# One block's convolution summed and turned on TensorE, its loads in order of first use, and the other blocks' softmax moved one period later

**Profiler page.** The page is one execution under the profiler, slowest core; times in us unless marked ns, Lnnn a source line. Parts: engine busy times, 40 slices in busy tenths (PEclk is TensorE's granted clock), DMA queues, the critical chain, the costliest instruction groups (busy, mean ns, idle before and its releaser), DMA issues.

```text
span 1244.7 us, 26500 instructions
## 1 busy us (share of the span) xinstructions
PE 1207.3 (97%) x10700; PEld 1042.1 (84%) x10700; DVE 880.5 (71%) x1353; ACT 650.6 (52%) x1176; POOL 57.1 (5%) x43
## 2 busy tenths in 40 slices
PE   5679999999999999999999999999999999999998
PEld 4458998989889898888989888898988889888877
DVE  7588677686867768677686867768686776864555
ACT  2554655545455464655545465554545546454554
POOL 6450100000000000000000000000000000000000
PEclk9899999999999999999999999999999999999999
DMA  5340101010010100001010010101001010000000
GB/s 167 83 120 2 34 1 45 2 46 1 1 45 2 45 1 18 28 2 45 1 46 1 2 45 1 46 1 45 1 1 46 1 45 1 14 1 1 14 8 20
DMA packets 11766, 32.00 MB, mean 26 GB/s; under 512 B 1048, under 2 KB 5784, under 8 KB 11544
## 3 DMA queue, kind: packets, MB, share of 16 engines
q1 hardware_dynamic: 11672, 30.53, 7.6%
HBM read 24.24 MB, written 6.29 MB: 25 GB/s over the span
## 4 chain that ended last, share of the span: by engine, by line
PE 92%; DVE 4%; ACT 2%; DMA 1%; issue 1%; POOL 0%; SPq 0%; ACTq 0%; DVEq 0%; POOLq 0%
PE up_bank L830 34%; PE acc L845 23%; PE up_bank L836 17%; PE acc L852 16%; DVE hid_lo L701 1%; DMA stage<-in_moe_w_val_dram 1%; DMA window<-in_x_dram 1%; DVE prod_even L588 1%; DVE prod_odd L588 0%; DVE sum_even L592 0%; ACT hidden L439 0%; DVE hidden L693 0%; PE acc L1148 0%; PE acc L1182 0%; DVE sum_odd L592 0%
## 5 line engine op out<-in xcount | busy, mean ns | idle before, releaser
L830 PE MATMUL up_bank<-in_hi,up_hi 64*128 64x512 f32 x1280 | 354.6, 398 | 20.3 <-DVE hidden L693 13.9
L830 PE MATMUL up_bank<-in_lo,up_hi 64*128 64x512 f32 x1280 | 348.0, 388 | 0.0
L830 PE MATMUL up_bank<-in_hi,up_lo 64*128 64x512 f32 x1280 | 347.9, 388 | 0.0
L845 PE MATMUL acc<-hid_hi,dn_hi 64*128 64x512 f32 x872 | 337.4, 387 | 0.0
L852 PE MATMUL acc<-hid_hi,dn_tail 64*128 64x512 f32 x872 | 337.2, 387 | 0.1
L845 PE MATMUL acc<-hid_lo,dn_hi 64*128 64x512 f32 x872 | 337.0, 386 | 0.0
L852 PE MATMUL acc<-hid_lo,dn_tail 64*128 64x512 f32 x872 | 337.0, 386 | 0.0
L845 PE MATMUL acc<-hid_hi,dn_lo 64*128 64x512 f32 x872 | 336.7, 386 | 0.0
L696 DVE SCALAR_TENSOR_TENSOR hidden<-hidden,up_bank 128x512 f32<-128x512 f32 x256 | 176.1, 688 | 196.7 <-ACT hidden L441 196.2
L701 DVE TENSOR_TENSOR hid_lo<-hidden,hid_hi 128x512 fp32r<-128x512 f32 x448 | 312.7, 698 | 1.2
L441 ACT ACTIVATE hidden<-up_bank,half_col 128x512 f32<-128x512 f32 x256 | 176.5, 690 | 226.2 <-DVE hid_lo L701 213.6
(11 more groups left out here) (101 smaller groups left out, 1463.5 us busy)
## 6 DMA issues: line engine op xcount, KB each, us to landing
window<-in_x_dram SPq DMA_DIRECT2D x14, 960.0 KB
out_dram<-out_rows SPq DMA_DIRECT2D x16, 384.0 KB, 2.3
stage<-in_moe_w_out_dram SPq DMA_DIRECT2D x7, 384.0 KB, 3.5
window<-in_x_dram SPq DMA_DIRECT2D x4, 472.5 KB
taps<-in_weight_gen_dram SPq DMA_DIRECT2D x1, 1568.0 KB, 12.4
stage<-in_moe_w_in_dram SPq DMA_DIRECT2D x4, 256.0 KB, 2.8
stage<-in_moe_w_gate_dram SPq DMA_DIRECT2D x3, 256.0 KB, 2.6
stage<-in_moe_w_val_dram SPq DMA_DIRECT2D x3, 256.0 KB, 8.2
```

Source lines behind the costliest of these rows:

```text
L830: return nc.tensor.matmul(dst[:, :], w[lane[half], col:col + P], a[lane[half], :], start=first and product == 0, stop=False)
L845: return nc.tensor.matmul(acc[y][0], w[lane[half], k, :], a[lane[half], n % RING, :], start=half == LOW and product == 0 and k == 0, stop= ...
```

**Old kernel.**

| what | value |
|---|---|
| median of 3 runs (lowest to highest) | 1245.95 us (1245.57 to 1246.41) |
| the profiled execution, its own time | 1246.55 us |
| its span, first to last instruction | 1244.7 us |
| TensorE / VectorE / ScalarE / GpSimd busy | 97% / 71% / 52% / 5% |
| mean granted TensorE clock | 0.997 |
| moved by DMA | 32.00 MB |
| first useful matmul | 33.89 us after the span's start |

**Computes.**

```python
out = einsum('bshk,bskhg->bshg', softmax(weight_gen), seven_last_rows_of_x)
g = out @ w_gate                     # 192 -> 1536
h = (silu(g) * (out @ w_val)) @ w_out        # 1536 -> 192
m = h @ w_in                         # 192 -> 2048
return (m * clip(m + 3, 0, 6) / 6) @ w2_out  # 2048 -> 192
```

**Patch.**

- **Loads.** The softmax weights of block 0 alone come first, on ScalarE's queue. SyncE's queue first loads the four own rows of block 0's window on all 128 partitions (384 KB), then the six rows before them (two transfers of 63 partitions). The first seven weight pieces have buffers of their own (three more buffers are borrowed), and pieces are ordered by first use. The window of block 1 is loaded after block 0's last product, the other blocks' softmax weights after the pieces of layer 1.
- **Block 0's convolution.** VectorE writes the normalised weights to a bank of PSUM and makes all seven products, the newest row first, in four buffers. No sums: TensorE turns each product with 16 matmuls of 64 x 64 against the identity, which accumulate in PSUM (plain matmuls, not in transpose mode). Between products stands one unused pair (`keep_warm(1)`). GpSimd's share is gone. Before it, 16 unused pairs of 128 columns on the identity replace the 66 pairs of 512.
- **Blocks 1 and 2's softmax** is done ahead of block 0's last product; Silu's table is loaded ahead of the first Silu by an extra small activation.
- **The rest of the softmax** goes to period 1: maxima and shifts (416 heads in four parts) in the slots of tiles 18 to 21, two exponentials at tiles 22 and 24.
- **First up tiles.** Tiles 0 and 1 start with the hi x hi products as soon as the high part is there; the tails come last (`first_up_tiles`).
- **Splits.** One weight piece per tile: pieces 7 to 15 at tiles 0 to 8 of period 0, pieces 16 to 23 at tiles 0 to 7 of period 1.

```diff
-WARM_SLOTS = 66
-EXP_TILES = (3, 6)
+EARLY = 3
+WARM_SLOTS = 16
...
+    pieces = up_pieces_1(0) + up_pieces_1(1) + [down_piece(1, w1_out, 0)]
+    OWN = len(pieces)
+    for c in range(2, C1):
+        pieces += up_pieces_1(c) + [down_piece(1, w1_out, c - 1)]
...
+    turns = [(0, n) for n in range(PIECES1 + STAGES - OWN)] + [(1, n) for n in range(N1)]
+    splits_at = {turn: q for q, turn in zip(range(OWN, PIECES), turns)}
...
+            load_window0()
+            for q in range(3):
                 load_piece(q)
+            sp.dma_start(taps[:, TAPS:EARLY * TAPS], taps_by_p[:, TAPS:EARLY * TAPS]).then_inc(s_taps_next, 16)
+            for q in range(3, OWN + 2):
+                load_piece(q)
+            sp.wait_ge(s_product0, K)
+            load_window1()
+            for q in range(OWN + 2, PIECES1):
+                load_piece(q)
+            sp.dma_start(taps[:, EARLY * TAPS:], taps_by_p[:, EARLY * TAPS:]).then_inc(s_taps_rest, 16)
...
+                product(w_psum, K - 1, first_products[0]).then_inc(s_product0, 1)
+                dve.wait_ge(s_halo0, B * 16)
                 dve.wait_ge(s_halo_zero, 2)
...
+                for k in range(1, K):
+                    if k == K - 1:
+                        shift_early()
+                    wait(dve, s_turned0, k - len(first_products) + 1)
+                    product(w_psum, k - 1, first_products[k % len(first_products)]).then_inc(s_product0, 1)
...
+                if fixed(i, 0):
+                    k = n if n < LAG else LAG + 2 * (n - LAG) + slot
...
+                if fixed(i, 1) and N1 + 6 <= n < N1 + 6 + HALF:
+                    if (n, slot) == (N1 + 6, 0):
+                        dve.wait_ge(s_taps_rest, 16)
+                    part = 2 * (n - N1 - 6) + slot
+                    shift_max(rest[part], rest[part + 1])
+                elif fixed(i, 1) and N1 + 6 + HALF <= n < N1 + 6 + PARTS:
+                    part = 2 * (n - N1 - 6 - HALF) + slot
+                    dve.wait_ge(s_tap_max, 3 + part)
+                    shift_sub(rest[part], rest[part + 1]).then_inc(s_shifted, 1)
...
+            def turn_products0():
+
+
+                for k in range(K):
+                    pe.wait_ge(s_product0, k + 1)
+                    rows = first_products[k % len(first_products)][:, :].rearrange("p (t d) -> p t d", t=STEPS)
+                    for t in range(STEPS):
+                        for half in (LOW, HIGH):
+                            nc.tensor.matmul(input_banks(0)[:, half, t * TAIL:(t + 1) * TAIL],
+                                             rows[lane[half], t, 0:P], ident[lane[half], lane[half]],
+                                             start=k == 0 and t == 0,
+                                             stop=k == K - 1 and t == STEPS - 1)
...
+                    if k < K - 1:
+                        mm.then_inc(s_turned0, 1)
+                        keep_warm(1)
+                mm.then_inc(s_in_cols, 1)
...
+            def first_up_tiles():
+
+                for product, s, value in ((0, s_w_hi, 2), (2, s_in1_lo, 1), (1, s_w_lo, 2)):
+                    if product == 0:
+                        pe.wait_ge(s_in1_hi, 1)
+                    pe.wait_ge(s, value)
+                    for at in (0, 1):
+                        y, (x, x_col), (z, z_col), _ = operands(at)
+                        up_main(LOW, x, y, x_col, product, first=True)
+                        mm = up_main(HIGH, z, y, z_col, product, first=True)
```

More of the change, by code:

```diff
@@ L75, in swiglu_hardswish_kernel, with up_pieces_1 @@
     HALF = PARTS // 2
-    rest = [2 * HEADS + part * (TPP * H - 2 * HEADS) // PARTS for part in range(PARTS + 1)]
-    pieces = []
-    for c in range(C1):
-        pieces += [("main", 1, w_gate, c * CW, c * CW), ("main", 1, w_val, c * CW, F1 + c * CW),
-                   ("tail", 1, None, c * CW, c * CW), ("down", 1, w1_out, c * CHUNK, c * CHUNK)]
-    PER1 = len(pieces) // C1
+    rest = [EARLY * HEADS + part * (TPP * H - EARLY * HEADS) // PARTS for part in range(PARTS + 1)]
+    def up_pieces_1(c):
+        return [("main", 1, w_gate, c * CW, c * CW), ("main", 1, w_val, c * CW, F1 + c * CW),
+                ("tail", 1, None, c * CW, c * CW)]
@@ L88, in swiglu_hardswish_kernel, with place_of @@
     PIECES = len(pieces)
-    PER2 = (PIECES - C1 * PER1) // C2
-    turns = [(0, n) for n in range(N1 - 2) if n not in EXP_TILES for _ in range(2)]
-    turns += [(1, n) for n in range(N1 - (PIECES - PER1 - len(turns)), N1)]
-    splits_at = {}
-    for q, turn in zip(range(PER1, PIECES), turns):
-        splits_at.setdefault(turn, []).append(q)
+    def place_of(kind, y, c):
+        return max(q for q, piece in enumerate(pieces) if piece[0] == kind and piece[1] == y
+                   and piece[3] // (CHUNK if kind == "down" else CW) == c)
@@ L99, in swiglu_hardswish_kernel @@
     loads = [2 if piece[0] == "tail" else 1 for piece in pieces]
-    landed = [16 * sum(loads[r] for r in range(q % STAGES, q + 1, STAGES)) for q in range(PIECES)]
+    landed = [16 * sum(loads[r] for r in range(q + 1) if buffer_of[r] == buffer_of[q]) for q in range(PIECES)]
+    freed_by = [max([r + 1 for r in range(q) if buffer_of[r] == buffer_of[q]], default=0) for q in range(PIECES)]
     with ExitStack() as ctx:
@@ L403, in _ @@
                 last.then_inc(s_w_lo, 1)
-                if q == PER1 - 1:
-                    for part in range(HALF):
-                        pool.wait_ge(s_tap_max, 3 + part)
-                        shift_on(nc.gpsimd, rest[part], rest[part + 1]).then_inc(s_share, 1)
         @block.scalar
@@ L414, in weight_hi @@
                 kind, y, _, _, at = pieces[q]
-                buf = stage[q % STAGES]
-                act.wait_ge(s_stage[q % STAGES], landed[q])
+                buf = piece_buf[buffer_of[q]]
+                act.wait_ge(s_stage[buffer_of[q]], landed[q])
                 if kind == "main":
@@ L460, in input1_hi, with input1_tail_hi0 @@
                 nc.scalar.copy(by_half(inp[1]["hi"][:, :]), main_cols(banks)).then_inc(s_in1_hi, 1)
+            def input1_tail_hi0():
+                for half in halves:
+                    last = nc.scalar.copy(by_half(inp[1]["tail_hi"][half, :]), tails0())
+                last.then_inc(s_in1_hi, 1)
             def input1_tail_hi(b, par):
@@ new lines, in first_up_tiles @@
+            def first_up_tiles():
[7 more added lines that the diff above has]
+                        mm = up_main(HIGH, z, y, z_col, product, first=True)
+                        if product == 1:
+                            mm.then_inc(s_halves, 1)
+                for at in (0, 1):
+                    pe.wait_ge(s_halves, at + 1)
+                    for k in range(3):
+                        low_up(at, k)
+                        high_up(at, k)
+                pe.wait_ge(s_in1_lo, 2)
+                pe.wait_ge(s_w_lo, up_piece[1, 0])
+                for at in (0, 1):
+                    for k in range(3, 6):
+                        low_up(at, k)
+                        high_up(at, k)
@@ L1244, in last_period @@
                     down_alone(i, n, first=n == TILES - LAG, last=n == TILES - 1)
-            pe.wait_ge(s_w_hi, 1)
-            for r in range(WARM_SLOTS):
-                for half in (LOW, HIGH):
-                    nc.tensor.matmul(up_bank[2 + half][:, :], up_hi[1][lane[half], 0:P], up_hi[1][lane[half], 0:COLS],
-                                     start=True, stop=True)
             pe.wait_ge(s_const, 1)
-            transpose_input(0)
+            keep_warm(WARM_SLOTS)
+            turn_products0()
             first_period()
```

229 lines of the change are left out of this document (120 added, 109 removed).

**Outcome.** Faster: a run takes 1.0% less time than it did.

The changed kernel takes 1232.66 us (median of 4 runs, 1232.27 to 1233.75) against 1245.76 of the kernel before beside it (1244.93 to 1246.41): a ratio of 0.9897 [0.9879, 0.9914], 13.1 us or 1.0% less. The forecast was 18.4 us less, and the stated range, 1216 to 1240 us, held the time. The span fell from 1244.7 to 1230.9 us, by 13.8.

The account below looks back on a forecast made before the run. TensorE's own pace bounds most of the run; only the start and period 0 can win. Start -13.8, period 0 -13.2, period 1 gated +3.3, plain +5.3 sum to -18.4: 1227.6 us from a median of 1245.95, range 1216 to 1240.

Parts of the forecast that it names:

- Weights ready at 6.3: Start: block 0's normalised softmax weights are ready by 6.3 us at the latest; the first product runs 6.3 to 7.3.
- Earlier rows at 8.5: Start: the six earlier window rows (567 KB) land between 7.3 and 10.5 us, taken as 8.5.
- Turning at 2.0 us per product: Start: 16 matmuls at 0.111 us and an unused pair per product, so TensorE, not VectorE, sets the pace.
- turning rivals at the high clock: Start: turning free, 0.6 us per product, 1223.2 us, chance 0.20; or slow, 3.9 per product, 1239 us, chance 0.10.
- the slower one: Start: fp32 matmuls in several passes at the low clock, 5.4 us per product, total 1250 us, chance 0.08.
- From the last turn to the first Silu, 4.1: Start: high part 0.6, 24 half-matmuls 2.7, tile 0's tails 0.7 and 0.1 more; first Silu at 25.4 us.
- Period 0, 35.8: Period 0, Silu to Silu: 35.8 us in place of 49.0, a gain of 13.2, bounds 7.0 and 19.7.
- Period 1, gated, loss 3.3: Period 1's gated tiles: eight pieces instead of four, GpSimd delaying VectorE's convolution; loss 3.3 us, bounds 0 and 8.
- the room of 2.4: Period 1's gated tiles: hidden product ends 1.3 us after its Silu, TensorE wants it at 3.7, hiding 2.4 us.
- Period 1, plain, loss 5.3: Period 1's plain tiles: slots 3.4, exponentials 1.8 and 0.6, Silu's table 0.4, less 0.9; bounds 3.5 and 9.5 us.
- a reserve of 0.9: Period 1's plain tiles: slack built up by then, taken off the 6.2 us of added work.
- The rest, nothing: Later periods: the run at TensorE's own pace is not touched by the change, 0 us.

Follow-up runs that it names:

- mixed_sums: Changed kernel with block 0's first two products turned singly, then two pairs summed on VectorE and a single, no unused pairs between: 1232.88 us.
- zero_pool0: Changed kernel with a constant in place of GpSimd's subtractions for the pieces of period 0: 1228.68 us.
- zero_pool1: Changed kernel with a constant in place of GpSimd's subtractions for the pieces of period 1: 1228.23 us.
- spread: Changed kernel with period 1's maxima in slot 1 of tiles 13 to 16, shifts at 18 to 21, four exponentials at 22 to 25: 1229.44 us.

**Why the prediction was right, and where it was off.**

The forecast was the likeliest case, and its mechanisms held in the start and in period 1's plain tiles. The sum was 4.6 us too good by the span. Period 0's hit was luck, and two things were missed: the room in period 1's gated tiles was not there, and the later periods were not left untouched. Term by term:

- **Weights ready at 6.3: 7.67.** The prediction moved the first softmax weights to ScalarE's queue at no cost and read 6.3 off as a late bound. They landed at 4.98, and the chain of maximum, shift, exponential, sum and division takes 2.7 us from there. No row showed what the change of queue and neighbours would do. The unused matmuls ended only when the first product was 0.4 us old, so the first turn began at 9.05 and the second at 10.93, where the prediction had 9.5 for the second.
- **Earlier rows at 8.5:** they were there when the second product began at 8.58, so they landed no later. That is close by chance: in mixed_sums, with the same loads up to there, that product waited for them until 9.16.
- **Turning at 2.0 us per product: 1.87**, the pair included. Taking the price from a multiplying matmul (0.111) and not from a transposition (0.034) was the right choice; 0.103 was measured. By the fourfold rule that the prediction cites from the Trainium skill it would have been 2.7. Per matmul, plain to transposed, the runs give 0.103/0.034 = 3.0, and the measurement decides. Both turning rivals at the high clock fall (0.6 and 3.9). So does the slower one: even at the low clock a turn without its pair takes 2.94 us and not 16 x 0.27 = 4.3, and the clock did not fall.
- **From the last turn to the first Silu, 4.1: 4.8.** The 24 half-matmuls took 25.84 - 22.59 = 3.25 us and not 2.7. The last turn ended at 21.9 (21.3 forecast). Together 1.3 us late.
- **Period 0, 35.8: 35.63, by two errors that cancel.** No piece was late. But tiles 0 to 4 took 9.3 us from Silu to Silu, not 7.5, and the next seven tiles 26.4, not 28.3. There GpSimd's price was too high: 7.7 us were taken for it, the middle of 5.5 to 9.8, and VectorE was held for 5.5 in the whole period. Without GpSimd (zero_pool0) the seven tiles take 22.2 us, two Silus 3.17 us apart, 0.06 above TensorE's 28 x 0.111.
- **Period 1, gated, loss 3.3: 4.67. The term that failed is the room of 2.4.** The prediction had VectorE held for 9.4 us and hid 6.1 of them: 2.6 on tiles 0 and 1, 1.2 of slack and 2.4 of room before TensorE wants the hidden product. VectorE was held for 7.5 us (zero_pool1). Some 1.1 of them fell on tile 1 and cost nothing. In the seven tiles of the convolution VectorE has no idle time, with or without GpSimd, and the Silus there take 26.6 us in place of 20.3: the 6.3 us held there counted in full, since the next Silu waits for `tile_lo` in VectorE's own order and not for TensorE. Then 1.2 came back in one step behind the convolution (1.96 in place of 3.17), which is the slack. So 5.1 us were lost. The kernel before had 0.4 of such a loss itself.
- **Period 1, plain, loss 5.3: 6.69.** Slots and exponentials were sized well (3.4 and, without its table, 1.1 forecast; 3.0 and 1.6 measured). With both tables in full the parts add up to 3.0 + 1.6 + 2.6 = 7.2, so about 0.5 was hidden, where the prediction had a reserve of 0.9. Silu's table was taken as 0.4. At this cut it costs its whole 1.28 us: it stands in ScalarE's order behind the last `round_hi` and a wait of 0.93 for `tile_lo`. The prediction named the free places in its own reading, but did not ask for the work to be put there. Slot 1 lies beside the Relu, and 0.85 us of ScalarE per tile are idle; with work cut to these sizes, spread takes back 4.2 of the 6.7.
- **The rest, nothing: -0.40.** The prediction says that nothing of the change touches the run at TensorE's own pace. The load of Silu's table in each period of the loop does, at about 1.9 us over eleven periods; the cut at period 14's end hides most of it. A small Silu between the last exponential and the loop, as the changed kernel has one ahead of its first Silu, might leave one load in place of thirteen. It wasn't tried.
- **Signs in the profile.** First product at 7.71 (6 to 7 said), turns 1.88 apart (2), last turn at 20.3 to 21.9 (21), clock 1.00 (full), first Silu 26.75 (25.4), last Silu of period 0 at 62.38 (61), gated Silus up to 4.44 apart (over 3.2), 4.3 us of gaps on TensorE in 20 us of plain tiles (5). None of the signs that would have made it wrong is there.

**What to carry to other kernels.**

A slot is not free because its engine is idle on average: read which operation the next wait hangs on, put work only beside that chain (here slot 1 and the 0.85 us behind a Relu), and cut it to the size of the hole. Room for a delay must be looked for on the engine that is delayed: where VectorE has no idle time, what holds it counts in full, whatever time TensorE has to spare. Before work is taken off TensorE in a start, ask what its gaps do to its clock: two turns fewer were worth nothing here, since much of the rest then ran at half the pace. When an exponential is moved next to a loop, look at the number of table loads afterwards. A term that comes out right may be two errors; a run that takes one cause away shows it. An operand in PSUM and splits placed where VectorE's slots are empty are two ways around GpSimd's hold on VectorE; the first is worth something only where VectorE sets the pace.
